# The wait for the output stores moved from GpSimd's program to SyncE's

### What is the reference?

```python
logits = x @ w_gate + modality_bias[modality_id]
e_idx = np.argmax(logits, axis=1)
...
for e in range(E):                       # E = 8 experts, hidden size F = 1024
    mask = e_idx == e
    h = np.maximum(x[mask] @ w1[e], 0.0)
    out[mask] = gate_w[mask, None] * (h @ w2[e])
```

### What was edited?

SyncE's program, after its weight loads, now waits until the plan is there, reads the tile count and waits until all stores have landed (`s_out` at 16 times the count), and then adds one to `s_passed`, a semaphore on which nothing waits. GpSimd's program ends when it has issued its last store; it no longer waits for that store to land. No other engine's program is changed.

```diff
@@ routed_experts, end of SyncE's program
                     sp.sem_inc(s_passed, 1)
                     ex.load_quarter(sp, e, n, w1, w2)
 
+        sp.wait_ge(s_plan, 1)
+        sp.wait_ge(s_out, 16 * tile_count(sp))
+        sp.sem_inc(s_passed, 1)
+
     @block.gpsimd
...
@@ end of GpSimd's program
         pool.wait_ge(s_plan, 1)
         total = tile_count(pool)
         each_tile(pool, total, body)
+
         store(last_tile(pool))
-        pool.wait_ge(s_out, 16 * total)
```

### What does the profiler show before the change?

The page is one execution under the profiler, slowest core; times in us unless marked ns, Lnnn a source line. Parts: engine busy times, 40 slices in busy tenths (PEclk is TensorE's granted clock), DMA queues, the critical chain, the costliest instruction groups (busy, mean ns, idle before and its releaser), DMA issues.

```text
span 806.8 us, 15685 instructions
## 1 busy us (share of the span) xinstructions
PE 788.0 (98%) x4983; PEld 702.0 (87%) x4984; DVE 432.9 (54%) x893; ACT 232.5 (29%) x429; POOL 85.3 (11%) x132
## 2 busy tenths in 40 slices
PE   7999999999999999999999999999999999999994
PEld 4888899999999999999999999998788888888882
DVE  3566543323334688886568888865744333352221
ACT  2433322323323232222343223242123212321110
POOL 3643000000000000000000000001121121212101
PEclk9999999999999999999999999999999999999998
DMA  9996241221212212124531221242453311111100
GB/s 216 235 241 118 73 139 39 79 67 50 78 43 76 76 43 78 45 72 124 177 92 40 78 70 47 75 161 93 153 188 109 138 39 39 52 39 39 40 13 14
DMA packets 101781, 72.34 MB, mean 90 GB/s; under 512 B 46190, under 2 KB 87278, under 8 KB 101616
## 3 DMA queue, kind: packets, MB, share of 16 engines
q1 hardware_dynamic: 82256, 51.44, 23.4%
q0 software_dynamic: 4384, 16.33, 5.8%
q10 hardware_dynamic: 15104, 4.07, 2.8%
HBM read 62.61 MB, written 9.74 MB: 90 GB/s over the span
## 4 chain that ended last, share of the span: by engine, by line
PE 94%; DVE 2%; DMA 2%; issue 1%; SPq 0%; POOL 0%; POOLq 0%; DVEq 0%
PE wide L1305 37%; PE bank L1788 23%; PE bank L1324 19%; PE bank L648 2%; PE bank L1812 2%; PE wide L713 2%; PE wide L680 2%; PE bank L703 1%; PE bank L620 1%; PE wide L261 1%; DMA qk_tail<-in_k_dram 1%; DMA xg<-x_rows,take 1%; PE bank L625 1%; PE wide L1336 1%; PE bank L340 1%
## 5 line engine op out<-in xcount | busy, mean ns | idle before, releaser
L1305 PE MATMUL wide<-x,wh 128*128 128x384 f32 x1136 | 289.3, 335 | 0.0
L1305 PEld LDWEIGHTS wide<-x,wh 128*128 128x128 f32 x1136 | 206.9, 188 | 6.1
L1305 PE MATMUL wide<-x,wl 128*128 128x384 f32 x568 | 190.7, 336 | 0.0
L1305 PEld LDWEIGHTS wide<-x,wl 128*128 128x128 f32 x568 | 106.6, 188 | 0.0
L1788 PE MATMUL bank<-expert_whl,hTh 128*128 (+1 forms) x304 | 96.2, 398 | 0.0
L1788 PE MATMUL bank<-expert_whl,xTh 128*128 (+1 forms) x296 | 93.1, 395 | 0.0
L1036 DVE TENSOR_TENSOR hid<-wide,a_sb 128x384 f32<-128x384 f32 x71 | 39.8, 560 | 98.9 <-PE wide L1305 58.2
L910 ACT ACTIVATE hh<-hid 128x384 fp32r<-128x384 f32 x72 | 37.8, 525 | 180.0 <-DVE hid L1036 169.9
L1324 PE MATMUL bank<-wh,hl 128*128 128x512 f32 x216 | 85.4, 396 | 0.0
L1324 PE MATMUL bank<-wl,hh 128*128 128x512 f32 x216 | 85.3, 395 | 0.0
L1324 PE MATMUL bank<-wh,hh 128*128 128x512 f32 x216 | 84.5, 391 | 0.0
(11 more groups left out here) (242 smaller groups left out, 919.7 us busy)
## 6 DMA issues: line engine op xcount, KB each, us to landing
expert_raw<-in_moe_w_dram SPq DMA_DIRECT2D x12, 1024.0 KB, 5.2
raw<-in_moe_w_a_dram SPq DMA_DIRECT2D x36, 256.0 KB, 3.2
raw<-in_moe_w_b_dram SPq DMA_DIRECT2D x36, 256.0 KB, 3.8
raw<-in_moe_w_out_dram SPq DMA_DIRECT2D x36, 256.0 KB, 2.7
q_nat<-in_q_dram SPq DMA_DIRECT2D x16, 256.0 KB, 5.3
k_nat<-in_k_dram SPq DMA_DIRECT2D x28, 128.0 KB, 4.8
x_rows<-x POOLq DMA_DIRECT2D x2, 1548.0 KB, 7.3
v_nat<-in_v_dram ACTq DMA_DIRECT2D x22, 128.0 KB, 5.0
```

Source lines behind the costliest of these rows:

```text
L1305: last = pe.matmul(ps[:, 0:HALF], w[par][m][:, P * t:P * t + P], x[:, g, part, t, cols], start=(k0 == 0), stop=(k0 == 3 * KD - 1))
```

### What were the times without the change?

| | |
|---|---|
| time, median of 3 runs | 808.96 us (808.89 to 810.09) |
| profiled execution: its own time | 808.59 us |
| profiled execution: span of the trace | 806.8 us |
| PE busy (matmuls) | 788.0 us, 98% |
| DVE busy | 432.9 us, 54% |
| ACT busy | 232.5 us, 29% |
| POOL busy | 85.3 us, 11% |
| mean granted clock of TensorE | 0.994 |
| chain that ended last | PE 94%, DVE 2%, DMA 2%, issue 1% |

### What was expected?

PE's 94% of the chain was taken as untouched, with only the end shortened by GpSimd's drain: 808.96 - 0.2 + 0.0, or about 808.8 us. It predicted 808.7 us, range 807.6 to 809.6.

### What happened to the run time?

About level: a run takes 0.26% less time than it did.

The changed kernel takes 807.55 us (median of 21 runs, 805.54 to 808.72), the kernel before 808.96 us (21 runs, 807.47 to 810.77). The ratio is 0.9974, with a 95% interval of 0.9965 to 0.9982: clearly, if slightly, faster. That is the ratio of the means (807.20 to 809.31 us); the medians alone give 0.9983. The profiled execution took 805.55 us, with a span of 803.6 us, where that of the kernel before had 806.8 us.

A forecast was written before the change was run, and what follows sets the result against it.

The forecast's parts named there:

- The path and its structure: At the program's end: one engine must still await the landing; idle SyncE can, while GpSimd closes during the 1.3 us flight.
- The size of the closing work: GpSimd's drain at the end, priced as at the start (188 ns, SyncE's 7 ns): about 0.18 us off the path.
- The 3.9 us between the landing and the end: From the last store's landing at about 802.85 us to the span's end at 806.8: some 3.95 us, no engine busy.
- The way to a clearly faster kernel that was named: GpSimd's closing work much longer, covering 1.3 us of flight and some 0.5 us of wake-up: 807.1 us; chance 0.14.

### Why was the prediction wrong: the closing drain of GpSimd?

The forecast was 808.7 us, no change, with 807.6 as its lower bound. The working gave 808.76 us, and 808.7 is that, rounded down. The kernel took 807.55 us against 808.96, 1.4 us less in the median, and the ratio, which is that of the means, was 0.9974 (0.9965 to 0.9982), over 0.2% faster. The cause below is worth 1.5 us, or 0.19%; that the ratio came out beyond 0.2% is owed to the mixture of clocks in the runs as well.

**The main cause.** At the end of the block each engine runs a drain, an instruction that closes its program, before all meet. GpSimd's drain takes 3.50 us here. Before, it stood behind GpSimd's wait for the last store to land: issue over at 801.54, landing seen and drain begun at 803.04, done at 806.54, end of the span at 806.8. With the wait on SyncE the drain no longer stands behind the landing: it ended 3.5 us after the store's issue (799.90 to 803.40), and the flight passes beside it, which takes 803.04 - 801.54 = 1.5 us off the path. The stretch from VectorE's last scaling to the end fell from 7.1 to 5.6 us. With GpSimd's wait put back beside SyncE's it was 7.1 us again, and the time 808.85 us against 808.80. With the wait on ScalarE instead of SyncE it was 5.6 us. With GpSimd's wait kept, but a drain set ahead of it, it was 5.9 us, and the closing drain 0.05 us. With the changed kernel taken a second time it was 5.6 us.

**The path and its structure: right.** It was said that the landing still has to be awaited by one engine, that SyncE is idle and ready, and that GpSimd could do its closing work during the 1.3 us in which the store flies. SyncE's new reads lay near 637 us, some 165 us before the end. The measured 1.5 us are that flight of 1.3 us and the 0.2 us from the landing to the drain's start.

**The size of the closing work: the step that failed.** It was put at 0.18 us, from GpSimd's drain at the start of the program, 188 ns against 7 ns on SyncE, and called the only row with such work on both engines. But that drain runs before GpSimd has issued a single DMA. At the end the drain took 3.50 us, 19 times as long, while SyncE's took 13 ns. So what limits the gain is the flight and not the length of the drain, and the gain was 1.5 us, not 0.2. The row of 3,500 ns was in the trace of the kernel before, under the line of the block (L116) and not under that of the program's start, and so was SyncE's of 13 ns, at 638.2 us. The 3.9 us between the landing and the end, in which no engine was busy, had been seen and left without an owner. This drain was 3.5 us of them.

The Trainium skill, "VectorE: DVE Perf Modes", section "The DRAIN you can't avoid", tells the runtime's own drains, before and behind a kernel, apart from others as constant ones of about 12 ns on all five engines. Whether the drains at the block's line are of that kind the trace does not say. In length it agrees for SyncE and ScalarE (13 ns at the end) and disagrees for GpSimd (188 ns at the start, 3,500 ns at the end); the measurement decides. That TensorE's took 4.27 us and VectorE's 0.77 us is no cost: both began while these engines' own last work was still running.

**The way to a clearly faster kernel that was named** was the one that came true: closing work much longer than at the start, hiding all of the flight. It put the gain at 1.8 us (807.1 us), 0.3 us more than the stretch from VectorE's last scaling to the end lost. It was given a chance of 0.14, because the drain was judged from the start of the program alone.

**The clock: not foreseen, and no part of the cause.** Of the 3.2 us between the spans of the two profiled executions (806.8 and 803.6), 1.7 us are no work of the change: in the first 16 us, where the programs are the same, a load of inputs took 0.3 us less, and the one ran at a granted clock of 0.57 (mostly 1.2 GHz) from 12 to 16 us and the other at 1.00 (2.4 GHz). A second profiled execution of the changed kernel ran at 0.57 there too; up to VectorE's last scaling it was 0.45 us slower than the kernel before, and behind it 1.5 us faster, with a span of 805.7 us. Among runs at like granted clocks the two kernels differ by 1.2 to 1.7 us, 1.5 on average. The medians of 21 runs moved by 1.4 us, the means by 2.1. Why more runs of the changed kernel were at the higher clock (10 of 29 against 7 of 42) is open; chance is not excluded, as the kernel with both waits, no faster than the kernel before, had five of 12 there.

**What bounds the end now.** SyncE is done with the landing at 801.3 us, and GpSimd's drain ends at 803.4. With a drain already taken in GpSimd's idle time ahead of the last store, the stretch fell from 5.6 to 3.5 us and the kernel took 805.48 us against 808.72 (ratio 0.9959, 0.9945 to 0.9974). The drain then ends within 0.1 us of the landing, and which of the two sets the end was not told apart.

### What carries over to other kernels?

At the end of a program look for the drains and semaphores of the block's own line, engine by engine, and give each stretch without busy engines an owner before pricing a change there; here a row from the start of the program was no measure for one at its end. An engine with long closing work should not be the one that waits for a store to land: the wait belongs to an engine whose closing work is short, here SyncE or ScalarE at 13 ns. Where such an engine is idle before its last piece of work, its drain can be taken there: a drain of GpSimd ahead of its last store took another 2.1 us off the stretch from VectorE's last scaling to the end (5.6 to 3.5 us).

### What did the runs show of the hardware?

- GpSimd's first drain after its indirect gathers and stores took 3.4 to 3.5 us whenever it came: right behind the last store's issue (3.5 us), after its landing (3.50 us), or 3 to 4 us after the issue of the store before it (3.42 us, twice). The next drain with nothing in between took 0.05 us, and one with a single indirect store in between ended 1.4 us after that store's issue. So it is not the flight of the last store. Whether it is work left behind by what GpSimd issued, or a cost of the first such drain whatever came before, is open; no run changed the number of GpSimd's DMAs by more than one.
- The mean granted clock of a run fell into one of four groups, some 0.002 apart, in both kernels, and the medians of the groups ranged over 3.1 us before (807.13 to 810.24). That is twice the effect that was to be measured, so here a change of 0.2% was better read from the last stretch of the trace, behind VectorE's last scaling, than from a single time.
